# 48 rows or 128: the operands of the left-over matmul in the last stage of an attention, soft-MoE and bilinear kernel

### What is the reference?

```python
logits = x @ phi                       # 3072 x 32
d = softmax over tokens of logits      # per slot
slot_input = d.T @ x                   # 32 x 320
h = relu(slot_input[e] @ w1[e]); slot_out[e] = h @ w2[e]     # 8 experts, 4 slots each
c = softmax over slots of logits       # per token
y = c @ slot_out                       # 3072 x 320
out = ((y @ w_a) * (y @ w_b)) @ w_out  # 1536 hidden, 3072 x 320
```

### What does the change do?

Both operands of the thirteenth matmul get 128 rows. Rows 48 to 127 are zero on both sides, set by GpSimd once: P4r whole (128 x 3072 words) after GpSimd's first pair product and after `slot_ps`, since `dz` has to be read first; W4r whole (128 x 320 words) at the end of GpSimd's program. VectorE waits for the first before each copy into P4r and for the second before it writes W4r. The 48 rows with data are written as before.

```diff
@@ semaphores
-            "dz_zero", "dz_a", "dz_v", "ltok_ps", "lsub_sb", "e_tok", "ed_ready", "slot_ps", "part_sb", "seld_sb",
+            "dz_zero", "p4_zero", "w4_zero", "dz_a", "dz_v", "ltok_ps", "lsub_sb", "e_tok", "ed_ready", "slot_ps", "part_sb", "seld_sb",
@@ GpSimd
             for t in range(2, 18, 3):
                 pair_products(pool, g, t).then_inc(one["pair_g"], 1)
+                if t == 2:
+
+                    pool.wait_ge(one["slot_ps"], 1)
+                    g.memset(P4r[:, :].bitcast(F32), 0.0).then_inc(one["p4_zero"], 1)
...
                     w_out_low(pool, g, NFT // 2 + i - 1).then_inc(one["wol_g"], 1)
+
+            g.memset(W4r[:, :].bitcast(F32), 0.0).then_inc(one["w4_zero"], 1)
@@ VectorE
             def last_rows(g):
+                v_.wait_ge(one["p4_zero"], 1)
                 v_.wait_ge(one["q_ps"], g + 1)
...
             v_.wait_ge(one["w4h_sb"], 1)
+            v_.wait_ge(one["w4_zero"], 1)
             v.scalar_tensor_tensor(out=W4r[0:48, :], in0=W4h[0:48], scalar=cs[0:48, C_LOW:C_LOW + 1], in1=ps[6][0:48, 0:DM],
@@ TensorE
             def out_last_shift(t):
-                mm(out_ps(t)[:, 0:DM], P4[0:48, t], W4r[0:48, :], start=False, stop=True).then_inc(one["o_ps"], 1)
+                mm(out_ps(t)[:, 0:DM], P4[:, t], W4r[:, :], start=False, stop=True).then_inc(one["o_ps"], 1)
```

### What did one profiled run look like?

One profiled execution on the slowest core, in us unless ns is written; L12 is line 12 of the kernel. 1 busy time (PEld: TensorE's weight loads), 2 busy tenths in 40 slices (PEclk: granted clock), 3 DMA queues, 4 the chain that ended last, 5 costly groups with the idle time before them and its releaser, 6 DMA issues.

```text
span 307.5 us, 8073 instructions
## 1 busy us (share of the span) xinstructions
PE 267.3 (87%) x3288; PEld 211.3 (69%) x3288; DVE 199.6 (65%) x465; ACT 100.4 (33%) x163; POOL 96.5 (31%) x116
## 2 busy tenths in 40 slices
PE   0658898929998999998999999984979999999996
PEld 0556777718887888875694466663647678888885
DVE  6955587717785877893592255689999865353340
ACT  4675311201331332224420145482112334324321
POOL 8504353413353434643010043127876200000000
PEclk9999999968999999999999999997899999999999
DMA  7738766897699747208999998000000002121121
GB/s 269 296 99 276 191 187 175 275 333 207 183 362 269 222 130 214 81 4 330 416 426 406 423 449 354 22 0 0 2 0 0 1 2 85 66 85 65 66 85 64
DMA packets 20132, 54.73 MB, mean 178 GB/s; under 512 B 3744, under 2 KB 14144, under 8 KB 18432
## 3 DMA queue, kind: packets, MB, share of 16 engines
q1 hardware_dynamic: 20096, 54.23, 50.8%
HBM read 49.99 MB, written 4.23 MB: 176 GB/s over the span
## 4 chain that ended last, share of the span: by engine, by line
PE 69%; DVE 13%; DMA 6%; SPq 5%; issue 4%; ACT 3%; DVEq 0%; ACTq 0%
PE ps L953 60%; DMA attn<-kk 4%; PE ps L1167 3%; PE ps L1042 3%; DVE Zlr L898 3%; SPq L382 2%; DVE tlow L915 2%; SPq L388 1%; DVE wolr L354 1%; ACT Zhr L634 1%; DMA attn<-scratch_G 1%; ACT xTreg L556 1%; DMA scratch_G<-xTreg 1%; PE ps L1173 1%; DMA xTreg<-ig 1%
## 5 line engine op out<-in xcount | busy, mean ns | idle before, releaser
L953 PE MATMUL ps<-attn 128*64 128x96 f32 (+3 forms) x1968 | 94.0, 249 | 13.2 <-DMA attn<-kk 7.0
L953 PEld LDWEIGHTS ps<-attn 128*64 128x64 f32 (+1 forms) x1968 | 82.3, 137 | 26.1 <-issue 11.9
L493 POOL TENSOR_TENSOR attn<-attn 128x160 f32<-128x160 f32 x48 | 21.1, 461 | 70.9 <-issue 31.1
L730 DVE SCALAR_TENSOR_TENSOR attn<-attn,small,ps 128x41 f32<-128x41 f32 x176 | 30.8, 246 | 4.6 <-PE ps L953 4.6
L556 ACT COPY xTreg<-ps 80x512 f32<-80x512 f32 x24 | 13.5, 584 | 58.4 <-PE ps L1042 58.4
L953 PE MATMUL ps<-Whr,Phr 128*128 128x320 f32 x96 | 32.1, 334 | 0.0
L953 PE MATMUL ps<-Whr,Plr 128*128 128x320 f32 x96 | 29.7, 309 | 0.0
L953 PE MATMUL ps<-Wlr,Phr 128*128 128x320 f32 x96 | 29.6, 309 | 0.0
L713 DVE TENSOR_TENSOR attn<-ps,attn 128x512 f32<-128x512 f32 x24 | 16.5, 689 | 17.1 <-issue 11.1
L362 POOL TENSOR_TENSOR tlow<-freg 128x512 f32<-128x512 f32 x12 | 19.2, 1604 | 19.3 <-DVE freg L889 10.2
L923 DVE TENSOR_TENSOR Plr<-tail,Phr 128x512 fp32r<-128x512 f32 x20 | 13.8, 690 | 15.9 <-ACT Phr L640 15.9
(11 more groups left out here) (161 smaller groups left out, 453.2 us busy)
## 6 DMA issues: line engine op xcount, KB each, us to landing
attn<-kk SPq DMA_DIRECT2D x24, 416.0 KB, 4.5
front<-w SPq DMA_DIRECT2D x2, 2560.0 KB, 9.8
tail<-w SPq DMA_DIRECT2D x2, 2560.0 KB, 12.5
xTreg<-w SPq DMA_DIRECT2D x4, 1280.0 KB, 13.1
attn<-v SPq DMA_DIRECT2D x48, 82.0 KB, 3.4
xreg<-og SPq DMA_DIRECT2D x4, 960.0 KB, 6.9
attn<-qT SPq DMA_DIRECT2D x48, 80.0 KB
xreg<-w SPq DMA_DIRECT2D x3, 1280.0 KB, 11.3
```

The source lines that it names most:

```text
L493: last = g.tensor_tensor(ksb[n % 2][:, c, 0:HU * D].rearrange("r (h e) -> r h e", h=HU), knb[n % 3][:, c], last_col[:, c].unsqueeze(2).to_ ...
L730: last = v.scalar_tensor_tensor(out=C[:, cc + 1, p], in0=C[:, cc, p], scalar=dcy[:, 2 * u + p, cc:cc + 1], in1=pUv[:, p, c, 0:VW], op0=ALU ...
L953: return t_.matmul(o_, l_, r_, start=start, stop=stop)
```

### What were the times without the change?

| what | value |
|---|---|
| median of 3 runs | 308.96 us |
| lowest, highest | 307.82, 309.29 us |
| span of the profiled execution | 307.5 us |
| its own time around the span | not given by the profile |
| TensorE matmuls busy | 267.3 us (87%) |
| VectorE, ScalarE, GpSimd busy | 199.6, 100.4, 96.5 us |
| mean granted TensorE clock | 0.976 |

### What was expected?

The prediction took TensorE's matmuls in the last stage to bound the kernel: 8.6 us from even steps and the last matmul's gain make 8.8, less 0.1 for waits, so 308.96 - 8.7 = 300.3 us, range 299.0 to 302.6.

### What happened to the run time?

Faster: a run takes 3.0% less time than it did.

The changed kernel takes 300.69 us (median of 4 runs, 299.59 to 301.71) against 309.12 us (307.82 to 309.44) before: ratio 0.9704, 95% interval 0.9665 to 0.9743; the two medians alone give 0.973. The kernel before has four runs now, where the prediction had three. The profiled execution took 301.71 us around a span of 299.9 us, so 1.8 us lie around the span and not the 1.5 that the prediction worked out; its sum goes by differences and does not change by it. The forecast was 300.3 us, 299.0 to 302.6.

What follows compares the result with a forecast made beforehand.

Steps and rivals of the forecast that it cites:

- TensorE alone sets the last stage: From the weight stage's last products to the end, only TensorE sets the time; the last piece is 62.60 us of matmuls.
- Even steps for all 13: Tile stage: every matmul takes 0.146 to 0.147 us, 287 steps in 41.9 to 42.2 us, 8.6 us less.
- The last matmul: End of the last tile: it starts 0.09 us sooner after its forerunner and lasts 0.10 us less.
- It is the shape, not the tensor: Around each tile's left-over matmul: the change of shape costs, 0.83 us for three steps against 0.44 even, not operands P4r and W4r.
- The head of a tile: Waits at each tile's first matmul might keep 0.05 us, 1.2 us in all (gain 7.6); as rival 0.05 to 0.15, 8%.
- Rule against it: Tile stage: by a skill rule, weight loads overlap matmuls only when row groups differ, so the time would stay at 309.0 us.
- Rivals 3 and 4: Tile stage: the change does nothing, 309.0 us, 3%; or TensorE loses its clock and the kernel is slower, 2%.
- Rival 4: Last stage, now denser: TensorE loses its clock; with 12 tiles at half clock 322 us; chance 2%.
- The zeroing: GpSimd's memset of P4r, 161.9 to about 164.6 us, takes 2.8 us and costs 0; W4r's takes 0.3 us, costs 0.
- Rival 2: At 163.7 us, before the hidden layer: the zeroing blocks VectorE's chain, 0.9 to 2.7 us, 301.2 to 303.0 us; 7%.
- The waits: VectorE's seven extra waits are already met; three or four may be on the path, some 0.03 us each, taken as 0.1.
- The sum: Whole kernel: 8.8 us gained less 0.1 us for waits, 8.7 us off the median 308.96, giving 300.3 us.

Runs made afterwards that it cites:

- 64 and 96 rows: Changed kernel with the left-over matmul cut to 64 or to 96 rows: 309.15 us and 300.87 us, against 309.53 us for the kernel before.
- the pairs: Kernel before, with the 48-row matmuls of tiles 2 to 23 issued two by two: 306.38 us against 309.53, ratio 0.9879.
- the middle: Kernel before, with the 48-row matmul of tiles 2 to 23 after the sixth 128-row one: 310.74 us against 310.82, ratio 0.9994.
- the doubled matmul: Kernel before, with the 48-row matmul both in mid-tile and at the end of tiles 2 to 23: 322.36 us against 310.82, ratio 1.0368.
- the zeroing alone: Changed kernel with the left-over matmul put back to 48 rows, zeroings and waits kept: 309.59 us against 309.53, ratio 1.0016.

### Why was the prediction right?

- *TensorE alone sets the last stage.* Right: the same chain, the same 354 matmuls. ScalarE and VectorE still wait, and TensorE for neither of them, though a tile is now 1.91 us.
- *Even steps for all 13.* Right: 42.09 us for 287 steps (forecast 41.9 to 42.2), 8.51 less than before (forecast 8.6).
- *The last matmul.* Right to 0.01 us: it starts 0.15 us after its forerunner and the eviction 0.35 us after that, against 0.24 and 0.44, together 0.18 us (forecast 0.19).
- *It is the shape, not the tensor.* Argued from one pair and one change of tensors, shown by 64 and 96 rows, the pairs, the middle and the doubled matmul. What counts in the rows is narrower than the text said: not the shape as written, since 96 rows cost next to nothing (0.14 us over the whole last piece), but on which side of a border between 64 and 96 they lie.
- *The head of a tile.* Misread in the earlier trace rows, without harm. Both rows there belong to tile 0. The step into the tile stage runs from the row below (kernel before, timeline) to 249.06 and takes 0.14 us; the step of 0.20 us stands behind tile 0's first matmul. The two steps together are 0.05 us over two even ones, so the size was right and the place was not, for a tile whose operands had only just come. From tile 2 on a head cost nothing: 287 steps at 0.1467 us leave no room for it.

```profile
248.92 0.31 PE L953 MATMUL ps<-wohr,Zlr 128*128 128x320 f32 x1
```

- *Rule against it.* The Trainium skill, "TensorE: Matmul & The Clock Gate", Part 3, The mechanism, lets a weight load overlap matmuls in flight only where row groups differ. This case contradicts it for equal row groups: the load from P4r with all 128 rows runs beneath a 128-row matmul (287.05). That a load of 48 or 64 rows did not says less, since its rows are among those of the 128-row matmul. The same section also names a background weight buffer into which a load may go ahead; the prediction left that out, and the trace can't show whether that is what happens here.
- *Rivals 3 and 4.* The idle time before the loads is gone, and the granted clock stayed at 1.00: both fall. Rival 4 counted one stretch at half clock in the kernel before, and there are two: from 66 to 69 us the granted clock is 0.50 as well, at the end of six microseconds without a matmul.
- *The zeroing.* Forecast 2.8 us long and free, measured 2.66 us and free. The rule of the Trainium skill, "SBUF — State Buffer", SBUF: two separate sides, by which a two-port operation of VectorE would wait, made no difference here: the reciprocal took 0.36 us within the memset and started 1.81 us after the copy, as before. Whether it is such an operation no run here shows. Rival 2 falls.
- *The waits.* Forecast 0.1 us, measured 0.10 (80.12 to 80.22 us; 80.21 with the zeroing alone).
- *The sum.* Forecast 8.7 us less, measured 8.59 between the two fixed points, and 8.4 by the medians. The second set of the same kernel gave 7.2 us by the medians, with the same last piece; that the difference is scatter of the early part fits its profile and is not shown for the other runs. The range held both. That the median (300.69 us) came within 0.4 us of the forecast is therefore in part luck; the size of the gain rests on the last piece, 8.69 us shorter.

### What carries over to other kernels?

Look at the distances of the starts, not at the durations: an odd-shaped matmul in an even run cost 0.39 us more than an equal one, at 0.147 us a step. Where TensorE sets the time and a matmul has few rows beside neighbours of 128 (48 and 64 paid here, 96 did not), or fewer columns (one site here, 48 against 128), pad it with zeros to their shape. Or issue the odd ones in a row, if that does not uncover work that lay beneath a wait: it halved the price for pairs and lost 0.44 us in the weight stage.

### What was not expected of the hardware?

The threshold: between 64 rows (steps 0.24, 0.33, 0.25 us) and 96 rows (0.15, 0.14, 0.15 us) the whole price appears at once, so that padding to 96 rows would have done nearly as well. The prediction did not have it; ahead of the 96-row run it was held likelier, 60 to 40. Counts between 64 and 96, or below 48, were not tried. And its evenness: 0.39 us an excursion whether alone, halved in number (4.24 us for 11), in mid-tile, or doubled (11.74 us for 22, each with one more matmul).
